# Attention inputs issued in the stage before, and routing one slot earlier, in a fused attention and two-layer MLP kernel

### What is the reference?

```python
# x (8, 8, 512, 64), state (8, 8, 32, 64): B, H, S, D
scores = scale * np.matmul(x, state.transpose(0, 1, 3, 2))      # softmax over the slots
xread = np.matmul(a, state)
scores2 = scale * np.matmul(state, x.transpose(0, 1, 3, 2))     # softmax over the tokens
sread = np.matmul(a2, x)
attn_out = np.concatenate([xread, sread], axis=2)
x = attn_out.transpose(0, 2, 1, 3).reshape(-1, 512)            # 8 * (512 + 32) rows

xn = x / rms * rms_g                                            # gated MLP, d_model 512, d_ff 1536
x = silu(xn @ w_gate) * (xn @ w_val) @ w_out

do_compute = x @ w_skip > 0                                     # experts, 512 -> 1024 -> 512
e_idx = np.argmax(x @ router, axis=1)
out = x + gate_w * (relu(x @ w1[e_idx]) @ w2[e_idx])            # only where do_compute
```

### What does the change do?

SyncE issues the attention inputs of batch t + 2 in slot 16 of stage t, ahead of that slot's wait for a weight buffer, in place of those of batch t + 1 in slot 0 of stage t behind it; those of batch 1 are issued in the start-up. The routing of batch t - 1 moves: the router's logits are spread over slots 1 to 14, the choice of the expert goes from slot 16 to 15, the ranking on TensorE from 17 to 16, and the places from 18 to 16. In slot 16 ScalarE does the routing's exponential ahead of the squares.

```diff
-        SLOT_OF_SQ, SLOT_OF_NORM, SLOT_OF_PLACES = 2 * N_SEG, 2 * N_SEG + 1, 2 * N_SEG + 2
-        LOGITS_IN_SEG = (0, 4, 4, 0, 0, 3, 3, 4)
-        assert 2 * sum(LOGITS_IN_SEG) == CH * (1 + E)
+        SLOT_OF_SQ, SLOT_OF_NORM = 2 * N_SEG, 2 * N_SEG + 1
+        SLOT_OF_PICK, SLOT_OF_RANK = 2 * N_SEG - 1, 2 * N_SEG
+        LOGITS_IN_SLOT = (0, 4, 4, 0, 1, 3, 3, 4, 1, 4, 4, 0, 1, 3, 4)
+        assert sum(LOGITS_IN_SLOT) == CH * (1 + E)
...
# TensorE
-                elif 0 < t < B and s == SLOT_OF_NORM:
+                elif 0 < t < B and s == SLOT_OF_RANK:
                     if t < B - 1:
                         pe.wait_ge(att_act[G - 1], at_act(t + 1, "xr1"))
                     rank(t - 1)
...
# ScalarE
                 elif s == SLOT_OF_SQ and t < B:
+                    if t:
+                        route_exp(t - 1)
                     if t < B - 1:
                         squares(t + 1)
-                    if t:
-                        route_exp(t - 1)
...
# VectorE
-                elif t < B - 1 and s == SLOT_OF_NORM:
-                    normalise(t + 1)
                 if 0 < t < B:
-                    if s < 2 * N_SEG:
-                        g, seg = slot_part(s)
-                        first = g * sum(LOGITS_IN_SEG) + sum(LOGITS_IN_SEG[:seg])
-                        for i in range(first, first + LOGITS_IN_SEG[seg]):
+                    if s < len(LOGITS_IN_SLOT):
+                        first = sum(LOGITS_IN_SLOT[:s])
+                        for i in range(first, first + LOGITS_IN_SLOT[s]):
                             logit(t - 1, i // CH, i % CH)
-                    elif s == SLOT_OF_SQ:
+                    elif s == SLOT_OF_PICK:
                         route_max(t - 1)
                         route_pick(t - 1)
                         route_mask(t - 1)
-                    elif s == SLOT_OF_PLACES:
+                    elif s == SLOT_OF_RANK:
                         label(t - 1)
                         rank_totals(t - 1)
                         rank_places(t - 1)
-                elif t == B:
+                if t < B - 1 and s == SLOT_OF_NORM:
+                    normalise(t + 1)
+                if t == B:
...
# SyncE
             def slot(t, s):
+                if t < B - 2 and s == SLOT_OF_SQ:
+                    load_att(t + 2)
                 if t and s % 2 == 0 and s // 2 + NWO < FC:
                     load_split(t, s // 2 + NWO)
                 if t < B and s % 2 == 0 and s // 2 + NWO >= FC:
                     load_split(t + 1, s // 2 + NWO - FC)
-                if t < B - 1 and s == 0:
-                    load_att(t + 1)
-                elif t < B - 1 and s == SLOT_OF_NORM:
+                if t < B - 1 and s == SLOT_OF_NORM:
                     store_slots(t + 1)
...
             for b in range(2 * KD):
                 load_block(b)
+            load_att(1)
             store_slots(0)
```

### What does the profiler show before the change?

How to read it: one execution, slowest core, us unless ns; L and a number is a source line. 1 busy time by engine, 2 the same in 40 slices (tenths; PEclk the granted TensorE clock), 3 DMA queues, 4 the chain that set the end, 5 groups by cost and what they waited for, 6 DMA issues and landing times.

```text
span 1448.8 us, 20602 instructions
## 1 busy us (share of the span) xinstructions
PE 1328.9 (92%) x6752; PEld 1105.4 (76%) x6753; DVE 707.5 (49%) x1598; ACT 453.0 (31%) x748; POOL 90.3 (6%) x119
## 2 busy tenths in 40 slices
PE   5699989979997997999799989999997699999996
PEld 4588868868876886787688768778896588888885
DVE  4455345536643654565356446545543822434524
ACT  2443422423232242233133323321322511323313
POOL 0000000010010001001000100010110011111111
PEclk8899999999999999999999999999998899999998
DMA  3453421141123114212311321132238822425520
GB/s 75 148 176 117 140 61 59 44 120 44 59 89 89 54 49 129 63 45 68 115 55 49 114 75 51 54 116 62 85 116 303 301 85 65 151 90 181 174 71 28
DMA packets 88295, 143.83 MB, mean 99 GB/s; under 512 B 44863, under 2 KB 44863, under 8 KB 88096
## 3 DMA queue, kind: packets, MB, share of 16 engines
q1 hardware_dynamic: 77920, 118.82, 25.9%
q0 software_dynamic: 6560, 17.23, 3.5%
q10 hardware_dynamic: 3744, 6.84, 1.6%
HBM read 109.91 MB, written 37.28 MB: 102 GB/s over the span
## 4 chain that ended last, share of the span: by engine, by line
PE 72%; DMA 7%; DVE 6%; ACT 5%; issue 4%; SPq 3%; POOL 2%; ACTq 1%; DVEq 0%; POOLq 0%
PE ps_g L419 6%; PE ps_g L421 5%; PE ps_g L420 5%; PE ps_v L419 5%; PE ps_v L421 5%; PE ps_v L420 5%; PE ps_o L439 5%; PE ps_o L437 5%; PE ps_o L438 5%; DMA sorted_rows<-y,place 3%; PE ps_o L564 3%; PE ps_o L566 2%; PE ps_o L565 2%; PE ps_b L376 2%; PE ps_b L352 2%
## 5 line engine op out<-in xcount | busy, mean ns | idle before, releaser
L914 DVE TENSOR_TENSOR hraw<-ps_g,hraw 128x512 f32<-128x512 f32 (+1 forms) x108 | 71.4, 662 | 261.8 <-ACT hraw L666 261.8
L419 PE MATMUL ps_g<-weights_sb 128*128 128x512 f32 (+1 forms) x432 | 175.8, 407 | 10.8 <-DVE hraw L914 10.8
L419 PE MATMUL ps_v<-weights_sb 128*128 128x512 f32 (+1 forms) x432 | 171.2, 396 | 0.0
L421 PE MATMUL ps_g<-weights_sb 128*128 128x512 f32 (+1 forms) x432 | 168.4, 390 | 0.0
L420 PE MATMUL ps_g<-weights_sb 128*128 128x512 f32 (+1 forms) x432 | 168.1, 389 | 0.0
L421 PE MATMUL ps_v<-weights_sb 128*128 128x512 f32 (+1 forms) x432 | 164.0, 380 | 0.0
L420 PE MATMUL ps_v<-weights_sb 128*128 128x512 f32 (+1 forms) x432 | 163.2, 378 | 0.0
L437 PE MATMUL ps_o<-weights_sb,h_hi 128*128 128x512 f32 x408 | 160.5, 393 | 0.1
L937 DVE SCALAR_TENSOR_TENSOR product<-y,wrb 128x512 f32<-128x512 f32 x252 | 159.1, 684 | 0.0
L439 PE MATMUL ps_o<-weights_sb,h_lo 128*128 128x512 f32 x408 | 159.0, 390 | 0.0
L673 ACT ACTIVATE h_hi<-hraw 128x512 fp32r<-128x512 f32 (+1 forms) x108 | 65.7, 608 | 298.5 <-DVE hraw L920 298.5
(11 more groups left out here) (243 smaller groups left out, 2085.9 us busy)
## 6 DMA issues: line engine op xcount, KB each, us to landing
weights_sb<-wo_split SPq DMA_DIRECT2D x96, 512.0 KB, 3.6
raw_sb<-in_moe_w SPq DMA_DIRECT2D x18, 512.0 KB, 5.3
xa<-in_x SPq DMA_DIRECT2D x64, 128.0 KB, 2.2
out<-y SPq DMA_DIRECT2D x8, 1024.0 KB, 4.3
xr<-sorted_rows ACTq DMA_DIRECT2D x26, 257.0 KB, 2.8
sorted_rows<-xres SPq DMA_DIRECT2D x8, 771.0 KB, 7.4
xres<-sorted_rows POOLq DMA_DIRECT2D x24, 257.0 KB, 3.0
wo_split<-weights_sb SPq DMA_DIRECT2D x12, 512.0 KB, 2.9
```

The source lines that it names most:

```text
L419: pe.matmul(ps[:, 0:w], whi, xhi, start=(k == 0), stop=False)
L421: last = pe.matmul(ps[:, 0:w], wlo, xhi, start=False, stop=(k == KD - 1))
L914: dve.tensor_tensor(hraw[:, 0:w], ps_g[:, 0:w], hraw[:, 0:w], ALU.mult).then_inc(gmul, 1)
```

### How fast was the old version?

| what | value |
|---|---|
| time, median of 3 runs | 1454.32 us (1452.1 to 1457.1) |
| profiled execution: own time, span | 1450.41 us, 1448.8 us |
| granted TensorE clock, mean | 0.966 |
| TensorE busy (matmul) | 1328.9 us, 92% |
| VectorE busy | 707.5 us, 49% |
| ScalarE busy | 453.0 us, 31% |
| GpSimd busy | 90.3 us, 6% |
| chain that ended last: PE, DMA, DVE, ACT | 72%, 7%, 6%, 5% |

### Faster or slower?

Run time went down by 5.1%.

The changed kernel takes 1382.45 us (1380.59 to 1383.77), the kernel before beside it 1455.71 us (1452.1 to 1462.05). The ratio is 0.949, with a 95% interval of 0.946 to 0.953. The profiled executions differ by 66.6 us (spans 1448.8 and 1382.2 us).

The account below looks back on a forecast made before the run. TensorE was taken to set the pace in most stages, the change acting on its standstills. Gains of 38 + 11 + 11 + 7 = 67 us, less some 5 us, gave 1392 us, between 1380 and 1413 us.

Parts of the forecast that it names:

- The stops for the inputs: TensorE's waits for the attention inputs at stage starts: six of about 6.4 us, 38.1 us in all, go whole.
- A seventh wait for them: TensorE's wait for the attention inputs at the program's start, first such transpose at 7.4 us: it stays.
- the earlier routing: Routing one slot earlier: GpSimd's scatter starts right behind the roots, about 7 us earlier, no longer holding ScalarE's row copies.
- 10.8 us of waiting for the gate product: TensorE's waits for the gate product, held through ScalarE's copies by the scatter's last transfer: all 10.8 us go.
- The waits for the row places: Waits of the turned input for the row places: 8.2 us go, perhaps 7 of them net.
- The clock: Matmuls behind each stop for the inputs: some 4 us at half rate, 1.9 us lost per stop, 11 us over six.
- The 5 us taken back: Deduction for 16 issues ahead of stage 0's last weight blocks and new waits for VectorE: some 5 us.
- the forecast sum of 67 us: Gains over the kernel: inputs 38, clock 11, gate product 11, row places 7 us, before some 5 us taken back.
- the forecast of 1392 us: Whole changed kernel: 1392 us, between 1380 and 1413 us; chance of faster 0.95, within 0.3% 0.03, slower 0.02.
- The way to end slower that was named: SyncE: 16 issues, about 8 us, delay weights or slot store in eight stages; 1461 us; chance of slower 0.02.

### Why was the prediction right, and where its sum was off?

The main cause of the 73 us is that TensorE no longer stands still at the start of each stage. Before, SyncE issued the attention inputs behind a wait for a weight buffer which TensorE itself frees right before it needs those inputs. Six stops of about 6.4 us, 38.1 us in all, came from that, and they are gone. With the early inputs alone the kernel took 1407.9 us against 1453.2 us; with nothing but the order of two calls on SyncE exchanged, so that the inputs go ahead of the wait in the same slot, it took 1406.7 us.

| us, from the profiles | before | inputs alone | routing alone | both |
|---|---|---|---|---|
| span | 1448.8 | 1407.0 | 1433.4 | 1382.2 |
| TensorE waits for the attention inputs | 45.5 | 7.4 | 45.6 | 7.3 |
| TensorE waits for the gate product | 10.8 | 12.7 | 2.0 | 2.0 |
| TensorE waits for the row places | 8.2 | 8.2 | 0 | 0 |
| TensorE busy | 1328.9 | 1322.4 | 1329.4 | 1315.8 |
| stages 1 to 7, length | 875.4 | 830.3 | 855.7 | 802.4 |
| TensorE busy in them | 819.4 | 811.5 | 817.5 | 802.4 |
| experts' part, length | 319.4 | 322.6 | 323.0 | 324.2 |

- The stops for the inputs: 38 us forecast, 38.2 us measured. A seventh wait for them, at the start of the program, stays, as forecast.
- The forecast let the earlier routing start GpSimd's scatter of the rows right behind the roots there, about 7 us earlier, and so free ScalarE's copies of the next stage's rows: measured 6.6 us earlier, and ScalarE's 32.0 us of waiting for the scatter are gone. Of TensorE's 10.8 us of waiting for the gate product, all forecast to go, 8.8 us went: the 9.6 us of stages 3 to 7 altogether, while one wait in stage 0, where no scatter has started, grew from 1.1 to 2.0 us. The waits for the row places gave 8.2 us where 7 were forecast. With the routing moved alone the kernel took 1437.6 us against 1453.2 us.
- The clock is a term that was mis-sized: forecast 11 us, 1.9 us of half clock behind each of the six stops. In stages 1 to 7 TensorE's busy time fell by 17.0 us. One such stretch, with about 4 us of work, stood for all six in the forecast; together the six stretches at half clock hold 28.3 us of TensorE's work, the longest 5.5 us, and half of that, 14.2 us, is my estimate of the clock's price. What the other 2.8 us are was not tried; a first product behind a wait takes 0.50 us in the chain, against 0.23 us. Nor were the stops the whole cause: with the inputs alone the busy time of these stages fell by 8.0 us, since in four of them the half clock (1.2 GHz, matmuls of 0.43 us against 0.23 us) came back behind the wait of about 2 us for the gate product; with the routing alone it fell by 1.9 us. Only when both waits are gone does the clock stay at its upper level through these stages. So the two halves are worth more together: spans shorter by 41.8 and 15.4 us apart, by 66.6 us together; 7.1 of the 9.4 us over are TensorE's busy time over the whole span, 1.9 us the gate product's wait that grew when only the inputs were early. The Trainium skill, on its page "TensorE: Matmul & The Clock Gate", section "HAM oscillation — how this bites in real kernels", describes the pattern in which a wait for a transfer throttles the clock and the work behind each such wait starts at the low rate. The trace agrees for the stops of 6.4 us: in the kernel before, the 4.1 us of work behind the stop that ends at 452.1 us ran at a granted clock of 0.50.
- The 5 us taken back are the step that failed. The forecast saw them in the 16 issues of attention inputs that stand ahead of the last weight blocks of stage 0, and in new waits for VectorE. The one new wait of TensorE in the stages is 1.1 us, once, late in stage 0, and the wait for the gate product in stage 0 grew by 0.9 us; in stages 1 to 7 it has work without a gap. At the end of stage 0 TensorE began to turn in (transpose) the next rows at 169.1 us, against 167.5 us before; but it began at 170.9 us in the kernel with the two calls exchanged, whose issues in stage 0 are those of before, so 1.6 us cannot be told from what two executions differ by.
- Without the 5 us the forecast sum of 67 us meets the 66.6 us of the profiles, but that is in part luck. The gain in stages 1 to 7 is 73.0 us, above the sum, and 4.8 us were lost in the experts' part, which the change leaves as it was and of which the forecast says nothing. That part took 321.8 to 324.2 us in the five other kernels' executions and 319.4 us in the one before; why is open. The medians fell by 73.3 us, because the runs of before lie between 1452 and 1462 us and its profiled one took 1450.4 us. Both this and the 5 us put the forecast of 1392 us above the measured 1382.45 us.
- The way to end slower that was named, 16 issues that hold up weights or the slot store in each of eight stages, did not come. The issues stand in six stages (0 to 5) and take about 8 us of SyncE where the next weights are wanted only in the next stage, and TensorE has no wait in stages 1 to 7.

### What carries over to other kernels?

Where a queue that issues several kinds of transfers runs in order, look at what each issue stands behind: a wait that the consumer itself releases right before it wants the data costs the whole issue and landing (here 6.4 us a stage), and exchanging two calls may be all that it takes. When TensorE is the bottleneck, add the matmuls at the low clock behind each stop to its price, but do not credit them to one stop: a shorter wait nearby can take the clock down in its place, so remove both.

### What did the runs show of the hardware that was not expected?

A wait of TensorE of about 2 us for the gate product was followed by the low clock in some stages and not in others. It stands once in each of stages 3 to 7 of the four kernels that keep the late routing. With the inputs issued in slot 16 of the stage before, ahead of the weight buffer's wait, four of the five waits (1.8 to 2.5 us) were followed by a granted clock of 0.57 in a stretch of 4 us, and one of 2.1 us was not. With the same inputs issued behind that wait it was two of five (2.5 and 1.9 us), with the two calls exchanged two of five (both 2.2 us), and in the kernel before none of five (1.7 to 2.2 us). So the length of the wait alone does not decide: 1.8 us was enough in one kernel and 2.2 us was not in another. What else decides was not tried. The Trainium skill says on its page "TensorE: Matmul & The Clock Gate", section "What's actually happening", that the number of slow matmuls at a kernel's start differs between runs of one kernel. Here the mean granted clock of four executions of the changed kernel lies between 0.976 and 0.982 of full speed; which of its matmuls were slow is known for one execution alone, so no run here shows that number.
